# Routed expert rounds: the end of each search moved into the next round's products, and the gather moved behind two weight splits

### Which function is being tuned?

```python
def _moe2_ref(x, w_gate, w1, w2):
    N, D = x.shape
    E = w_gate.shape[1]
    cap = N // E
    logits = x @ w_gate
    flat = logits.flatten()
    order = np.argsort(-flat)
    assigned = -np.ones(N, dtype=np.int64)
    counts = np.zeros(E, dtype=np.int64)
    for idx in order:
        tok, e = (int(idx) // E, int(idx) % E)
        if assigned[tok] >= 0 or counts[e] >= cap:
            continue
        assigned[tok] = e
        counts[e] += 1
        if (assigned >= 0).all():
            break
    out = np.zeros((N, D), dtype=np.float32)
    for e in range(E):
        mask = assigned == e
        h = np.maximum(x[mask] @ w1[e], 0.0)
        out[mask] = h @ w2[e]
    return out
```

### Which lines change?

The last two search steps of round s, its tie, rank and row list move from the products of round s - 2 into those of round s - 1: the tie to part 9, the rank to part 14, the row list from part 10 to part 24. On GpSimd the gather for round s + 1 moves behind the last splits of round s and the first two of round s + 1. On VectorE the low parts get new places among the steps (`tail` and `head` take the place of `around`).

```diff
@@ -580,14 +580,13 @@
 
                 if s > 0:
                     scatter(s - 1, 2 * s)
-                weights(s, LOOK)
-                weights(s, LOOK + 1)
-                if s + 1 < E2:
-                    gather(s + 1, [(p_tk, 2 * s + 1)])
-                for f in range(LOOK + 2, FT):
+                for f in range(LOOK, FT):
                     weights(s, f)
                 if s + 1 < E2:
-                    for f in range(LOOK):
+                    weights(s + 1, 0)
+                    weights(s + 1, 1)
+                    gather(s + 1, [(p_tk, 2 * s + 1)])
+                    for f in range(2, LOOK):
                         weights(s + 1, f)
                     for c in range(KC):
                         rows(s + 1, c)
@@ -980,32 +979,40 @@
                 eng.wait_ge(v_ch, done[0])
                 step(eng.tensor_copy(taken_p, taken[:]))
 
-            def around(s):
-
+            def tail(s):
+
+                find(s, 5)
+                low_part(s - 1, 0)
+                judge(s, 5)
+                close(s)
+                low_part(s - 1, 1)
+                if s < E2 - 2:
+                    again()
+                low_part(s - 1, 2)
+                settle(s)
+                remove(last=(s == E2 - 2))
                 place(s)
+                low_part(s - 1, 3)
                 spots(0, 2)
-                low_part(s - 1, 0)
+                low_part(s - 1, 4)
                 spots(2, KC)
-                low_part(s - 1, 1)
+
+            def head(s):
+
                 find(s + 1, 0)
-                low_part(s - 1, 2)
+                low_part(s - 1, 5)
                 judge(s + 1, 0)
                 number(s)
                 find(s + 1, 1)
-                low_part(s - 1, 3)
                 judge(s + 1, 1)
+                low_part(s - 1, 6)
                 find(s + 1, 2)
                 judge(s + 1, 2)
                 find(s + 1, 3)
-                low_part(s - 1, 4)
+                low_part(s - 1, 7)
                 judge(s + 1, 3)
                 find(s + 1, 4)
                 judge(s + 1, 4)
-                find(s + 1, 5)
-                low_part(s - 1, 5)
-                judge(s + 1, 5)
-                close(s + 1)
-                low_part(s - 1, 6)
 
             step(eng.tensor_scalar(keys[:], keys[:], 0.0, None, ALU.add))
             prefer()
@@ -1051,56 +1058,37 @@
             spots(0, 2)
             low_part(0, 4)
             spots(2, KC)
+            low_part(0, 5)
+            number(1)
             find(2, 0)
-            low_part(0, 5)
             judge(2, 0)
-            number(1)
             find(2, 1)
+            low_part(0, 6)
             judge(2, 1)
             find(2, 2)
-            low_part(0, 6)
             judge(2, 2)
+            low_part(0, 7)
             find(2, 3)
-            low_part(0, 7)
             judge(2, 3)
-            for t in range(4, STEPS):
-                find(2, t)
-                judge(2, t)
-            close(2)
-            again()
-            settle(2)
-            remove()
-
-            for s in range(2, E2 - 3):
-                around(s)
-                again()
-                settle(s + 1)
-                low_part(s - 1, 7)
-                remove()
-
-            around(E2 - 3)
-            settle(E2 - 2)
-            low_part(E2 - 4, 7)
-            remove(last=True)
-
-            place(E2 - 2)
-            spots(0, 2)
-            low_part(E2 - 3, 0)
-            spots(2, KC)
+            find(2, 4)
+            judge(2, 4)
+
+            for s in range(2, E2 - 2):
+                tail(s)
+                head(s)
+
+            tail(E2 - 2)
             step(eng.tensor_reduce(left[:], om[:, 0:E2 - 1], AX.X, ALU.add))
             eng.tensor_scalar(eids[:, E2 - 1:E2], left[:], -float(sum(range(E2))), None, ALU.add).then_inc(r_e, 1)
-            low_part(E2 - 3, 1)
+            low_part(E2 - 3, 5)
             number(E2 - 2)
             step(eng.tensor_scalar(own_t[:], taken[:], 0.0, None, ALU.is_equal))
             eng.tensor_tensor_scan(cum[:, 1, 1:TILES + 1], ones_p, own_t[:], 0.0, ALU.mult, ALU.add).then_inc(r_as, 1)
-            low_part(E2 - 3, 2)
-            low_part(E2 - 3, 3)
+            low_part(E2 - 3, 6)
             place(E2 - 1)
             spots(0, 2)
-            low_part(E2 - 3, 4)
+            low_part(E2 - 3, 7)
             spots(2, KC)
-            for f in range(5, FT):
-                low_part(E2 - 3, f)
             low_part(E2 - 2, 0)
             low_part(E2 - 2, 1)
             number(E2 - 1)
@@ -1447,73 +1435,89 @@
             counts(2, 0)
             products(0, 30, 31)
             narrowed(2, 0)
-            products(0, 31, 33)
+            products(0, 31, 35)
             counts(2, 1)
-            products(0, 33, 34)
+            products(0, 35, 36)
             narrowed(2, 1)
-            products(0, 34, 36)
-            counts(2, 2)
-            products(0, 36, 37)
-            narrowed(2, 2)
-            products(0, 37, TURNED)
+            products(0, 36, TURNED)
             gathered(1, 0)
             gathered(1, 1)
             products(0, TURNED, TURNED + 1)
-            counts(2, 3)
+            counts(2, 2)
             products(0, TURNED + 1, TURNED + 2)
-            narrowed(2, 3)
+            narrowed(2, 2)
             products(0, TURNED + 2, TURNED + 3)
             gathered(1, 2)
-            products(0, TURNED + 3, TURNED + 4)
-            counts(2, 4)
-            products(0, TURNED + 4, TURNED + 5)
-            narrowed(2, 4)
-            products(0, TURNED + 5, TURNED + 7)
-            counts(2, 5)
+            products(0, TURNED + 3, TURNED + 7)
+            counts(2, 3)
             products(0, TURNED + 7, TURNED + 8)
-            narrowed(2, 5)
+            narrowed(2, 3)
             products(0, TURNED + 8, TURNED + 9)
 
-            STEADY = [(3, 1), (3, 1), (2, 1), (4, 1), (2, 1), (3, 1)]
-
             def around(s):
 
-                products(s - 1, 0, 10)
+                products(s - 1, 0, 1)
+                counts(s, 4)
+                products(s - 1, 1, 2)
+                narrowed(s, 4)
+                products(s - 1, 2, 5)
+                counts(s, 5)
+                products(s - 1, 5, 6)
+                narrowed(s, 5)
+                products(s - 1, 6, 9)
+                ties(s)
+                products(s - 1, 9, 14)
+                ranks(s)
+                products(s - 1, 14, 24)
                 numbers(s)
-                at_part = 10
-                for t in range(STEPS):
-                    in_count, in_flags = STEADY[t]
-                    products(s - 1, at_part, at_part + in_count)
-                    counts(s + 1, t)
-                    products(s - 1, at_part + in_count, at_part + in_count + in_flags)
-                    narrowed(s + 1, t)
-                    at_part += in_count + in_flags
-                products(s - 1, at_part, TURNED - 1)
-                ties(s + 1)
-                products(s - 1, TURNED - 1, TURNED)
+                products(s - 1, 24, 27)
+                counts(s + 1, 0)
+                products(s - 1, 27, 28)
+                narrowed(s + 1, 0)
+                products(s - 1, 28, 31)
+                counts(s + 1, 1)
+                products(s - 1, 31, 32)
+                narrowed(s + 1, 1)
+                products(s - 1, 32, 35)
+                counts(s + 1, 2)
+                products(s - 1, 35, 36)
+                narrowed(s + 1, 2)
+                products(s - 1, 36, TURNED)
                 gathered(s, 0)
                 gathered(s, 1)
-                products(s - 1, TURNED, TURNED + KC)
+                products(s - 1, TURNED, TURNED + 1)
+                counts(s + 1, 3)
+                products(s - 1, TURNED + 1, TURNED + 2)
+                narrowed(s + 1, 3)
+                products(s - 1, TURNED + 2, TURNED + KC)
                 gathered(s, 2)
-                products(s - 1, TURNED + KC, TURNED + KC + 1)
-                ranks(s + 1)
-                products(s - 1, TURNED + KC + 1, 2 * FT * KC)
-
-            ties(2)
-            ranks(2)
+                products(s - 1, TURNED + KC, 2 * FT * KC)
+
             with eng.Fori(2, E2 - 2) as s:
                 around(s)
 
             s = E2 - 2
-            products(s - 1, 0, 10)
+            products(s - 1, 0, 1)
+            counts(s, 4)
+            products(s - 1, 1, 2)
+            narrowed(s, 4)
+            products(s - 1, 2, 5)
+            counts(s, 5)
+            products(s - 1, 5, 6)
+            narrowed(s, 5)
+            products(s - 1, 6, 9)
+            ties(s)
+            products(s - 1, 9, 14)
+            ranks(s)
+            products(s - 1, 14, 24)
             numbers(s)
-            products(s - 1, 10, 16)
+            products(s - 1, 24, 31)
             ranks(E2 - 1)
-            products(s - 1, 16, 28)
+            products(s - 1, 31, TURNED)
+            turned(s)
+            products(s, 0, 3)
             numbers(E2 - 1)
```

(4 more changed lines are left out.)

### Where does the old version spend its time?

One profiled execution on the slowest core, in us unless ns is written; L12 is line 12 of the kernel. 1 busy time (PEld: TensorE's weight loads), 2 busy tenths in 40 slices (PEclk: granted clock), 3 DMA queues, 4 the chain that ended last, 5 costly groups with the idle time before them and its releaser, 6 DMA issues.

```text
span 1249.2 us, 22921 instructions
## 1 busy us (share of the span) xinstructions
PE 1184.3 (95%) x8662; PEld 1061.9 (85%) x8662; DVE 603.3 (48%) x1612; ACT 305.2 (24%) x669; POOL 361.8 (29%) x286
## 2 busy tenths in 40 slices
PE   4788999999999999999999999999998789999997
PEld 3666999999899999999999999998786678888997
DVE  8999221222322222224444287877563566665511
ACT  5676111111111111111111111112102123333552
POOL 5676300004300001700000520000005346666884
PEclk9999999999999999999999999999996789999999
DMA  7776100001100000300000100000031333343531
GB/s 268 251 269 241 52 0 0 0 0 50 51 0 0 0 0 0 114 0 13 13 12 0 31 20 25 25 25 26 1 128 45 121 110 102 124 132 97 170 102 38
DMA packets 29709, 82.93 MB, mean 66 GB/s; under 512 B 3936, under 2 KB 8416, under 8 KB 29664
## 3 DMA queue, kind: packets, MB, share of 16 engines
q1 hardware_dynamic: 26592, 72.89, 17.5%
q0 software_dynamic: 3072, 9.44, 2.3%
HBM read 72.88 MB, written 9.44 MB: 66 GB/s over the span
## 4 chain that ended last, share of the span: by engine, by line
PE 81%; DVE 9%; issue 5%; POOL 3%; ACT 1%; DMA 0%; DVEq 0%; ACTq 0%; POOLq 0%
PE ps L1183 26%; PE ps L1185 25%; PE ps L1184 25%; PE ps L1304 2%; POOL w_lo L566 1%; DVE ks L662 1%; DVE att L695 1%; DVE rs L667 1%; DVE own L685 1%; DVE st L677 1%; DVE xs L703 1%; POOL xg L572 1%; PE ps L1318 1%; PE ps L1251 1%; PE ps L1352 0%
## 5 line engine op out<-in xcount | busy, mean ns | idle before, releaser
L746 DVE SCALAR_TENSOR_TENSOR h_lo<-ps,h_hi 128x512 fp32r<-128x512 f32 x176 | 121.6, 692 | 403.5 <-ACT h_hi L429 403.0
L1183 PE MATMUL ps<-w_hi,h_hi 128*128 128x384 f32 x904 | 310.4, 343 | 1.6 <-DVE h_lo L746 1.5
L1185 PE MATMUL ps<-w_hi,h_lo 128*128 128x384 f32 x904 | 304.8, 337 | 0.0
L1183 PE MATMUL ps<-xs,w_hi 128*128 (+2 forms) x768 | 297.3, 387 | 7.9 <-POOL w_lo L566 6.4
L1184 PE MATMUL ps<-w_lo,h_hi 128*128 128x384 f32 x904 | 304.2, 337 | 0.0
L1185 PE MATMUL ps<-xs,w_lo 128*128 (+2 forms) x768 | 294.5, 383 | 0.0
L1184 PE MATMUL ps<-xs,w_hi 128*128 (+2 forms) x768 | 294.2, 383 | 0.0
L429 ACT ACTIVATE h_hi<-ps 128x512 fp32r<-128x512 f32 x176 | 105.5, 600 | 626.2 <-PE ps L1185 626.2
L566 POOL TENSOR_TENSOR w_lo<-w_raw,w_hi 128x768 fp32r<-128x768 f32 x64 | 116.1, 1836 | 260.6 <-ACT w_hi L449 260.3
L499 POOL TENSOR_TENSOR w_hi<-w_raw,zero_t 128x768 fp32r<-128x768 f32 x28 | 41.1, 1468 | 510.3 <-PE ps L1185 510.3
L1183 PEld LDWEIGHTS ps<-w_hi,h_hi 128*128 128x128 f32 x904 | 170.5, 189 | 8.7 <-issue 1.9
(11 more groups left out here) (176 smaller groups left out, 1071.2 us busy)
## 6 DMA issues: line engine op xcount, KB each, us to landing
w_raw<-experts SPq DMA_DIRECT2D x96, 384.0 KB, 3.1
rkv<-rkv_tok SPq DMA_DIRECT2D x24, 576.0 KB, 4.4
rk<-rk_t SPq DMA_DIRECT2D x24, 512.0 KB, 3.5
x_rows<-x_tok SPq DMA_DIRECT2D x4, 768.0 KB, 3.5
gate_two<-w_gate_rows SPq DMA_DIRECT2D x4, 384.0 KB, 3.2
w_raw<-w_gate_rows SPq DMA_DIRECT2D x8, 192.0 KB, 2.3
x_rows<-x_tok SPq DMA_DIRECT2D x8, 192.0 KB, 2.1
xg<-x_rows,idx POOLq DMA_INDIRECT x24, 3.2
```

The costliest lines, as they stand in the source:

```text
L746: eng.scalar_tensor_tensor(out=h_lo[:, f % SLOTS, :], in0=ps[:, 4 + f % SLOTS, :], scalar=0.0, in1=h_hi[:, f % SLOTS, :].bitcast(fp32), op ...
L1183: eng.matmul(out, a_hi, b_hi_, start=first, stop=False)
L1185: return eng.matmul(out, a_lo, b_hi_, start=False, stop=last)
```

### What were the times without the change?

| what | value |
|---|---|
| median of 3 runs | 1253.47 us (1249.67 to 1253.87) |
| profiled execution, its own time | 1250.98 us |
| its span in the trace | 1249.2 us |
| TensorE matmul, busy | 1184.3 us, 95% |
| VectorE, busy | 603.3 us, 48% |
| GpSimd, busy | 361.8 us, 29% |
| ScalarE, busy | 305.2 us, 24% |
| chain that ended last | TensorE 81%, VectorE 9%, issue 5%, GpSimd 3% |
| gather of rows (xg), issue to landing, median | 3.2 us |
| longest wait of TensorE for a tie (L956), 940 to 1249 us | 0.9 us |
| granted TensorE clock, 1020 to 1057 us and 1057 to 1094 us | 1.00 in both |
| granted TensorE clock, 980 to 990 us and 1010 to 1020 us | 0.60 and 0.52 |

### What was expected?

TensorE was taken to set the time in routed rounds, VectorE's work fitting under its products. Gains of 17 us against costs of 15, 1 and 6 us were summed to about +4 us, 1257 us; range 1244 to 1267 us.

### Faster or slower?

The kernel now needs 1.6% more time.

The changed kernel takes 1269.8 us (median of 4 runs, 1265.94 to 1273.57) against 1251.57 us for the kernel before, which with one more run than in the table above comes out 1.9 us lower: a ratio of 1.0162, with a 95% interval of 1.0131 to 1.0193. It is slower by 1.6%. The profiled execution took 1273.57 us with a span of 1271.8 us, the longest of the four, so that the sums from its trace come out a little larger than the difference of the medians.

What follows compares the result with a forecast made beforehand.

Steps and rivals of the forecast that it cites:

- The gains, about 17 us: First round's weight-split wait, the stand between rounds, half clock after both, and small waits go: about 17 us saved in all.
- the 6.4 us for a weight split: First round: TensorE stands 6.4 us because the gather waits for its row list ahead of two weight splits; this goes.
- the stand between rounds 1 and 2: Round 2's tie (0.9 us) and rank (3.1 us), an issue gap and some 3 us half clock go: 7 us.
- some 6 us of half clock after both: About 3 us of half clock after the weight-split wait and some 3 us after round 2's tie and rank go.
- The rank and row list wait 1.5 and 1.6 us in a steady round, a count 0.7 us: Steady rounds: VectorE's chain outlasts the product parts covering it; four rounds make 15 us of cost, the fifth 1 us.
- The gathers of rounds 6 and 7 land some 3 us late: Gather behind the next weights' second split lands late in rounds 6 and 7, with no counts to hide it: 6 us.
- The sum, +4 us: Whole kernel: gains and costs together make it about 4 us slower, 1257 us.
- New waits that lower the clock: Risk on the slow side: new waits lower the clock, towards 1268 us; chance 0.39 for slower by over 0.5%.

### Why was the prediction wrong?

The main cause of the measured 18 us is that the rank, the row list and the third count of each steady round stand too early among the products. TensorE stands 3.4 us a round for VectorE's chain, and its clock falls to the lower level after such stands. With these places set by VectorE's times (and three low parts on VectorE moved to suit) the kernel took 1249.85 us instead of 1269.8 us; with the stands kept but filled with matmuls that serve nothing it took 1259.95 us. As ratios to the kernel before measured beside each, these are 1.0162, 1.0094 with the stands filled, and 1.0022 with the new places. So about half of this loss is the stands and about half is the clock.

- *The gains, about 17 us.* The prediction counted the 6.4 us for a weight split, the stand between rounds 1 and 2, and some 6 us of half clock after both. Both stands are gone. The first two stretches from gather to gather, 97.6 us before, are 12.6 us shorter. About 5 us of this is counts that moved into later rounds (with the stands filled and the clock at 1.00, TensorE's busy time in the two windows that took them in is 5.0 us above that of the kernel before), and 3.6 us of new waits have come into the second stretch. By these numbers the gains are about 11 us, an estimate. What is missing is half clock that did not go: with the gather moved alone the 6.4 us wait vanished, but the two stretches became only 3.2 us shorter, with TensorE running 13.3 us at the lower level (granted clock 0.52) behind a wait of 1.9 us for the row list, where it had been 8.6 us (0.57) behind the 6.4 us.
- *The rank and row list wait 1.5 and 1.6 us in a steady round, a count 0.7 us.* The forecast set VectorE's chain, operation by operation, against the product parts that cover it. Measured were 1.3, 1.35 and 0.7 to 0.95 us; four rounds made 13.7 us where 15 us were forecast. Right. (For the row list the forecast set 7.1 us of VectorE against 5.3 us of product parts; that leaves 1.8 us, not 1.6 us.)
- *The gathers of rounds 6 and 7 land some 3 us late.* Measured were 2.85 and 2.8 us. Right. With the gather ahead of the next round's splits the second wait vanished and the first fell to 1.3 us; the median fell by 4 us, though the runs of the two kernels overlap.
- *The sum, +4 us.* This is the step that failed, in the term of the clock. (The terms as they stand make +5 us; that changes nothing.) It took some 6 us off for half clock that would go, priced the new waits by their idle time alone, and left the clock as a risk at the edge, "New waits that lower the clock would instead lengthen it towards 1268 us", without a reason for the price of nothing. Without the clock its terms make about 11 us more idle time (22 us of new waits, 11 us of old ones gone), and the traces show 8.9 us more (22.7 us before and 31.6 us after, from the first gather's transposes to the end). But in the same stretch TensorE's busy time, for the same matmuls, grew by 12.3 us, from 277.8 to 290.1 us, where the forecast took 6 us off. That, and not the size of the waits, separates the measured +18.2 us from the forecast. The clock did it: in the five windows from the gather of round 2 to that of round 7 (rounds counted from 0), the granted clock was 0.95, 0.89, 0.95, 0.97 and 0.91, where it had been 1.00. That is 26 us at the lower level (twice the missing share of each window), in which up to half, 13 us, is lost. The kernel before showed that such a price exists: stands of 0.9 and 3.1 us between two rounds were followed by 5.4 us of matmuls at a granted clock of 0.51. Its steady rounds held no waits of over 0.3 us, so what several short ones cost could not be read from them.

Of the clock, the Trainium skill, "TensorE: Matmul & The Clock Gate", section "A second HAM failure mode: psum-queue depth-cycling", tells of a kernel whose short stands between groups of matmuls came often enough to make the clock swing between its two levels. The traces here agree: no stand in the steady rounds was over 1.4 us; with three of them a round the clock was 0.89 to 0.95 in the three steady windows, and with the stands filled, or with only the one at the row list left, it was 1.00.

What stays open is why some rounds lose one stretch at the lower level, others two and a few none. Of three equal steady windows one had 0.89 and two 0.95; with the gather put ahead of the next round's splits, three had 0.89, but the window before them had 1.00 with the same three waits. With the stands filled, one wait of 2.9 us for gathered rows left the 29.8 us after it at 1.00. With the new places, one of the four steady rounds ran 4.5 us at a granted clock of 0.68 behind its single wait of 1.4 us, and the other three stayed at 1.00. So single executions of one kernel differ by several us through the clock, and the halves above are rough.

### What carries over to other kernels?

Where a fully busy TensorE shares a chain with another engine, price new waits that come several to a round twice, as idle time and as matmuls at the lower clock behind them; here the second price was about as large as the first. Take the same care with gains: here, half clock behind a removed wait came back behind a shorter one. Set the places of the narrow matmuls by the time that the other engine's chain takes; in the four steady rounds this gave nearly the whole loss back. When an operation moves, look again at what it then runs beside: with the gather moved alone the longest wait was gone, but a small comparison fell beside four weight splits and lasted 7.09 us, and the kernel became 0.5% slower.

### What was not expected of the hardware?

Some small VectorE operations lasted as long as GpSimd's work beside them. A comparison of 24 numbers a partition took 0.17 us alone, 3.58 us beside two weight splits and 7.09 us beside four that ran without a break (7.13 us); a conversion of the same size took 0.18 us, and 1.82 us where it met one split. Each time it ended with GpSimd's work. Other VectorE operations beside the same splits, such as the low parts and the spots, kept their times.

The Trainium skill, "SBUF — State Buffer", section "SBUF: two separate sides", states that VectorE's wide modes and GpSimd share a pair of ports that one of them holds alone while the other is blocked. The durations here agree, except that VectorE was held over several splits in a row and not for one instruction only. That these ports are the cause was not tested by a run.
